# Fused attention, feed-forward and gated convolution: the next chunk's first scores move into the block of this chunk's last values

### Which function is being tuned?

```python
# q, k, v: (8 batches, 8 heads, 576, 64); attention inside chunks of 64 positions
scores = scale * q_c @ k_c.T ; attn = softmax(scores) ; x = attn @ v_c      # -> x (8, 576, 512)
# feed-forward with layer norm
xn = (x - mean(x)) / sqrt(var(x) + 1e-6) * g_ln
x  = x + max(xn @ w_ch1, 0) @ w_ch2                                        # 512 -> 2048 -> 512
# gated convolution
h   = max(x @ w_in, 0)                                                     # 512 -> 1024
c   = conv of three taps along the sequence, per feature, of h
out = (h * sigmoid(c)) @ w_out                                             # 1024 -> 512
```

### What does the change do?

The attention steps of a chunk move from steps 2 to 10 to steps 1 to 8. Values are now done at steps 2, 4, 6 and 8, each in one block with the scores of the group that follows, and at step 8 that is group 0 of the chunk after the next. The transposes are done at steps 1, 3, 5 and 7, and `keep_x` at step 1 in place of step 2. Scores of chunk 1, group 0, are done ahead of the loop. The layer norm's first sum and mean move two steps earlier, its squares' sum and variance one. `ln_hi` moves from the place of `prob` to that of `square`, because `prob` is now in use across the chunk boundary. The last attending chunk is written out behind the loop, as it has no scores to do at its step 8.

```diff
-SCORE_AT = {2 * g + 2: g for g in range(GP)}
-TURN_AT = {f + 1: g for f, g in SCORE_AT.items()}
-VALUE_AT = {f + 2: g for f, g in SCORE_AT.items()}
-KEEP_AT = 2
-SUM_AT, MEAN_AT, SQSUM_AT, VAR_AT = 10, 11, 12, 13
+VALUE_AT = {2 * g + 2: g for g in range(GP)}
+TURN_AT = {f - 1: g for f, g in VALUE_AT.items()}
+KEEP_AT = 1
+SUM_AT, MEAN_AT, SQSUM_AT, VAR_AT = 8, 9, 10, 12
...
-    ln_hi, ln_lo = at("ln_hi", [NT], F32R, prob_at), at("ln_lo", [NT], F32R, probT_at)
+    ln_hi, ln_lo = at("ln_hi", [NT], F32R, used[0]), at("ln_lo", [NT], F32R, probT_at)
...
+    def after(c, gl_):
+        return (c, gl_ + 1) if gl_ + 1 < GP else (c + 1, 0)
...
             load_w1(0)
             load_w2(0)
+            load_w1(1)
+            load_w2(1)
...
+            sp.wait_ge(value_done, 1)
+            load_group(1, 0)
-            for n in range(1, FT // PER_LOAD):
+            for n in range(2, FT // PER_LOAD):
...
-            with sp.Fori(1, NC) as c:
+            with sp.Fori(1, NC - 1) as c:
                 for gl_ in range(GP):
-                    load_group(c, gl_)
+                    load_group(*after(c, gl_))
+            for gl_ in range(1, GP):
+                load_group(NC - 1, gl_)
...
             def values_and_scores(c, gl_):
 
                 values_wait(c, gl_)
-                scores_wait(c, gl_ + 1)
+                scores_wait(*after(c, gl_))
                 by_quarters()
                 for p in range(8):
                     value_mm = value_pair(c, gl_, p)
-                    score_mm = score_pair(c, gl_ + 1, p)
+                    score_mm = score_pair(*after(c, gl_), p)
...
-            def chunk(j, attend):
+            def chunk(j, attend, score_next=False):
                 for f in range(FT):
-                    if attend:
-                        if f in VALUE_AT and f in SCORE_AT:
+                    if attend and f in VALUE_AT:
+                        if score_next or VALUE_AT[f] + 1 < GP:
                             values_and_scores(j + 1, VALUE_AT[f])
-                        elif f in VALUE_AT:
+                        else:
                             values(j + 1, VALUE_AT[f])
-                        elif f in SCORE_AT:
-                            scores(j + 1, SCORE_AT[f])
                     up(j, f)
                     if attend:
                         if f in TURN_AT:
...
             for _ in range(WARM):
                 nc.tensor.matmul(ps[:, ATT, 0:P], ident[:, :], ident[:, :], start=True, stop=True)
+            pe.wait_ge(std0_done, 1)
+            scores(1, 0)
             pe.wait_ge(xnl_done, GP)
-            with pe.Fori(0, NC - 1) as j:
-                chunk(j, True)
+            with pe.Fori(0, NC - 2) as j:
+                chunk(j, True, True)
+            chunk(NC - 2, True)
             chunk(NC - 1, False)
...
-                    if attend and f in SCORE_AT:
-                        exps(j + 1, SCORE_AT[f])
+                    if attend and f in VALUE_AT and (score_next or VALUE_AT[f] + 1 < GP):
+                        exps(*after(j + 1, VALUE_AT[f]))
                     relu_hi(j, f)
```

More of the change, by code:

```diff
@@ L97, in build @@
     k_sb = place("k_sb", [SLOTS, 4 * G2])
-    prob_at = used[0]
     prob = place("prob", [4 * G2])
@@ L285, in load_group @@
                 g = c * GP + gl_
-                if not (isinstance(c, int) and c == 0):
+                if not (isinstance(c, int) and g <= GP):
                     sp.wait_ge(value_done, g - SLOTS + 1)
@@ L399, in scores_wait @@
                 pe.wait_ge(landed, count)
-                if not isinstance(c, int):
+                if not (isinstance(c, int) and c == 0):
                     pe.wait_ge(sub_done, c * GP + gl_)
@@ L414, in turn @@
                 pe.wait_ge(prob_done, c * GP + gl_ + 1)
-                if isinstance(c, int):
+                if isinstance(c, int) and c == 0:
                     need(pe, probT_done, gl_ - 1)
@@ L453, in values_and_scores, with feature_mean @@
                     value_mm = value_pair(c, gl_, p)
-                    score_mm = score_pair(c, gl_ + 1, p)
+                    score_mm = score_pair(*after(c, gl_), p)
                 value_mm.then_inc(value_done, 1)
                 score_mm.then_inc(score_done, 1)
-            def feature_mean(c, n, done):
+            def feature_mean(c, n, done, score_next):
                 pe.wait_ge(lnl_done, (c - 1) * 2 + n)
+                if n == 1 and score_next:
+                    pe.wait_ge(sub_done, c * GP + GP + 1)
                 nc.tensor.matmul(ps_mean, ones[:, :], ln_hi[:, :], start=True, stop=False)
@@ L520, in chunk @@
                         if f == MEAN_AT:
-                            feature_mean(j + 1, 1, mean_done)
+                            feature_mean(j + 1, 1, mean_done, score_next)
                         if f == VAR_AT:
-                            feature_mean(j + 1, 2, var_done)
+                            feature_mean(j + 1, 2, var_done, score_next)
                 down(j, FT - 2)
@@ L651, in hi_of_sum, with chunk @@
                 nc.scalar.copy(ln_hi[:, :], ln_sum[:, :]).then_inc(lnh_done, 1)
-            def chunk(j, attend, split_weights=False, split_out=False):
+            def chunk(j, attend, score_next=False, split_weights=False, split_out=False):
                 for f in range(FT):
-                    if attend and f in SCORE_AT:
-                        exps(j + 1, SCORE_AT[f])
+                    if attend and f in VALUE_AT and (score_next or VALUE_AT[f] + 1 < GP):
+                        exps(*after(j + 1, VALUE_AT[f]))
                     relu_hi(j, f)
@@ L735, in _ @@
             first_hi(3)
-            chunk(0, True, split_weights=True)
-            with act.Fori(1, NC - 1) as j:
-                chunk(j, True)
+            exps(1, 0)
+            chunk(0, True, True, split_weights=True)
+            with act.Fori(1, NC - 2) as j:
+                chunk(j, True, True)
+            chunk(NC - 2, True)
             chunk(NC - 1, False, split_out=True)
@@ L814, in less_max @@
                 dve.wait_ge(max_done, g + 1)
-                need(dve, turn_done, g - 1 if isinstance(c, int) else g)
+                need(dve, turn_done, g - 1 if isinstance(c, int) and g <= GP else g)
                 nc.vector.tensor_tensor(by_pair(prob_at_group(c, gl_)[:, :]), by_pair(ps_score(c, gl_)), wide(largest),
@@ L884, in residual, with chunk @@
                     nc.vector.tensor_tensor(x_cur[:, d, :], ps_out(d), x_cur[:, d, :], ALU.add).then_inc(x2_done, 1)
-            def chunk(j, attend):
+            def chunk(j, attend, score_next=False):
                 for f in range(FT):
+                    score = attend and f in VALUE_AT and (score_next or VALUE_AT[f] + 1 < GP)
                     if attend:
@@ L890, in chunk @@
                             take_values(j + 1, VALUE_AT[f])
-                        if f in SCORE_AT:
-                            less_max(j + 1, SCORE_AT[f])
+                        if score:
+                            less_max(*after(j + 1, VALUE_AT[f]))
                         if f == MEAN_AT:
@@ L898, in chunk @@
                     if attend:
-                        if f in SCORE_AT:
-                            normalise(j + 1, SCORE_AT[f])
+                        if score:
+                            normalise(*after(j + 1, VALUE_AT[f]))
                         if f == MEAN_AT:
@@ L954, in _ @@
             first_lo(3)
-            with dve.Fori(0, NC - 1) as j:
-                chunk(j, True)
+            less_max(1, 0)
+            normalise(1, 0)
+            with dve.Fori(0, NC - 2) as j:
+                chunk(j, True, True)
+            chunk(NC - 2, True)
             chunk(NC - 1, False)
```

### Where does the old version spend its time?

How to read it: one execution, slowest core, us unless ns; L and a number is a source line. 1 busy time by engine, 2 the same in 40 slices (tenths; PEclk the granted TensorE clock), 3 DMA queues, 4 the chain that set the end, 5 groups by cost and what they waited for, 6 DMA issues and landing times.

```text
span 1311.8 us, 20615 instructions
## 1 busy us (share of the span) xinstructions
PE 1292.9 (99%) x8460; PEld 1100.9 (84%) x8460; DVE 675.0 (51%) x1012; ACT 384.6 (29%) x621; POOL 68.6 (5%) x73
## 2 busy tenths in 40 slices
PE   6899999999999999999999999999999999999999
PEld 5788888888888888888888888888999999989987
DVE  4654553544544545545445445113956656666661
ACT  3533212212312313213213213114733323333330
POOL 0433000000000000000000000402000000000000
PEclk9999999999999999999999999999999999999999
DMA  9120020110110110110120100311111101101001
GB/s 368 34 73 25 32 72 24 38 66 24 56 48 24 56 48 24 56 60 12 56 72 0 56 24 0 133 64 69 37 35 44 68 24 52 68 16 60 32 17 57
DMA packets 29102, 69.65 MB, mean 53 GB/s; under 512 B 2448, under 2 KB 2448, under 8 KB 28560
## 3 DMA queue, kind: packets, MB, share of 16 engines
q1 hardware_dynamic: 24320, 59.79, 12.9%
q10 hardware_dynamic: 4752, 9.44, 1.8%
HBM read 50.35 MB, written 18.87 MB: 53 GB/s over the span
## 4 chain that ended last, share of the span: by engine, by line
PE 98%; DVE 1%; ACT 0%; DMA 0%; issue 0%; SPq 0%
PE ps L380 31%; PE ps L382 30%; PE ps L381 30%; PE ps L430 2%; PE ps L394 1%; PE ps L420 1%; PE ps L550 1%; DMA k_sb<-in_kk 0%; PE ps L462 0%; PE ps L461 0%; PE ps L476 0%; DVE row_max L813 0%; PE ps L468 0%; ACT x_next L688 0%; DVE prob_first L816 0%
## 5 line engine op out<-in xcount | busy, mean ns | idle before, releaser
L877 DVE SCALAR_TENSOR_TENSOR hl<-ps,hh 128x512 fp32r<-128x512 f32 x144 | 99.5, 691 | 328.5 <-ACT hh L634 328.5
L380 PE MATMUL ps<-xnh,w1h 128*128 128x512 f32 x576 | 228.7, 397 | 0.3 <-issue 0.3
L380 PE MATMUL ps<-hh,w2h 128*128 128x512 f32 x576 | 227.5, 395 | 0.0
L382 PE MATMUL ps<-xnh,w1l 128*128 128x512 f32 x576 | 224.7, 390 | 0.0
L382 PE MATMUL ps<-hh,w2l 128*128 128x512 f32 x576 | 224.6, 390 | 0.0
L381 PE MATMUL ps<-xnl,w1h 128*128 128x512 f32 x576 | 224.5, 390 | 0.0
L381 PE MATMUL ps<-hl,w2h 128*128 128x512 f32 x576 | 224.2, 389 | 0.0
L634 ACT ACTIVATE hh<-ps 128x512 fp32r<-128x512 f32 x144 | 85.5, 594 | 417.2 <-PE ps L382 417.2
L380 PEld LDWEIGHTS ps<-xnh,w1h 128*128 128x128 f32 x576 | 108.1, 188 | 24.3 <-DVE xnl L931 0.4
L382 PEld LDWEIGHTS ps<-hh,w2l 128*128 128x128 f32 x576 | 108.1, 188 | 23.2
L382 PEld LDWEIGHTS ps<-xnh,w1l 128*128 128x128 f32 x576 | 108.1, 188 | 22.8
(11 more groups left out here) (104 smaller groups left out, 1842.9 us busy)
## 6 DMA issues: line engine op xcount, KB each, us to landing
qv_sb<-in_qv SPq DMA_DIRECT2D x34, 512.0 KB, 3.4
x_scratch<-x_cur ACTq DMA_DIRECT2D x9, 1024.0 KB, 4.3
y_raw<-x_scratch SPq DMA_DIRECT2D x8, 1152.0 KB, 5.6
out<-o_sb SPq DMA_DIRECT2D x36, 256.0 KB, 2.0
k_sb<-in_kk SPq DMA_DIRECT2D x34, 256.0 KB, 3.5
w_raw<-in_w SPq DMA_DIRECT2D x8, 1024.0 KB, 14.8
wi_raw<-in_w_in SPq DMA_DIRECT2D x1, 2048.0 KB, 7.5
wo_raw<-in_w_out SPq DMA_DIRECT2D x1, 2048.0 KB, 8.5
```

The lines of the kernel that those rows point to most:

```text
L380: nc.tensor.matmul(o, wh, xh, start=first, stop=False)
L382: return nc.tensor.matmul(o, wl, xh, start=False, stop=last)
L877: nc.vector.scalar_tensor_tensor(hl[:, f % RING, :], ps_hid(f), 0.0, hh[:, f % RING, :].bitcast(F32), ALU.max, ALU.subtract).then_inc(hl_d ...
```

### What were the times without the change?

| | |
|---|---|
| time, median of three (lowest to highest) | 1314.36 us (1313.01 to 1314.85) |
| profiled execution, first to last instruction | 1311.8 us (its own launch time is not listed apart) |
| TensorE busy, share of the span | 1292.9 us, 99% |
| TensorE share of the chain that ended last | 98% |
| VectorE, ScalarE, GpSimd busy | 675.0, 384.6, 68.6 us |
| granted TensorE clock, mean | 1.000 |

### What was predicted before the run?

The prediction took TensorE to bound the kernel, on the chain of waits for 98% of the span. Waits of 21.9 us plus 1.1 at the start, less 10.2 won, gave 12.8 us more: 1327.2 us, range 1320.5 to 1333.0.

### Did it help?

| | median us | lowest to highest |
|---|---|---|
| kernel before | 1314.61 | 1313.01 to 1314.92 |
| changed kernel | 1340.93 | 1339.98 to 1344.22 |

The account below looks back on a forecast made before the run.

Parts of the forecast that it names:

- the right sign: Whole kernel: slower, with chance 0.90; within 0.2% 0.04, faster by over 0.2% 0.06.
- A lone score block costs 1.27 us: TensorE, each of eight attending chunks: 1.73 us against about 0.46 for two ordinary slots; removing the blocks wins 10.2 us.
- the scores are nearly free inside the block of the last values: TensorE, merged block: scores expected to cost almost nothing, since they use the other quarters of the array.
- TensorE stands still 2.6 us in seven chunks and 3.65 us in the first: Steps 1 and 2: values wait for the probT copy behind ReLU and keep_x on ScalarE; 21.9 us lost.
- The scores of chunk 1, group 0, now ahead of the loop, cost 1.1 us: Ahead of the loop, where TensorE ends its warm-up as its input is ready: the moved block costs about 1.1 us.
- The strongest way to the other side: Steps 1 and 2: keep_x not in the copy's way, wait some 0.8 us a chunk, 6.4 in all; near 1311.7 us.
- Sum: Whole kernel: 21.9 + 1.1 - 10.2 = 12.8 us more, 1327.2 us.
- both its large terms: Whole kernel: 21.9 us lost to TensorE's waits, 10.2 us won from the removed lone score blocks.

### Why the forecast had the right sign and half the size

The main cause of the 26.3 us is one wait of TensorE in each of the eight attending chunks, and the clock that falls after it. The change puts the first transposes of a chunk's attention at step 1, where no down product follows them; the values that need their copy (ScalarE's, from PSUM to `probT`) are TensorE's next work, and on ScalarE that copy stands behind `keep_x`, which copies the chunk's new rows, 2048 columns, in 1.9 us. TensorE waits 2.71 us in most chunks (22.6 us in all eight), and behind each wait it runs at 1.2 GHz for some microseconds (granted clock 0.55 over 3.4 us in the chunk that was looked at). With the whole attention put one step later, so that a down product covers the copy, the kernel took 1304.85 us, 9.6 us less than the kernel before in the same series (1314.45 us). One chunk, by the distance from each to the next in the chain (the merged block is the one in which values and the next scores are interleaved):

| kernel | us a chunk | what the difference is |
|---|---|---|
| merged block, attention one step later, no wait | 95.20 | the lowest |
| changed, copy of `probT` put ahead of `keep_x` | 96.13 | 0.93 above the first row: the wait, 0.92 |
| before the change | 96.49 | 1.29 above the first row: the lone score block |
| changed, wait filled with eleven matmuls | 97.95 | 2.75 above the first row: the wait |
| changed | 99.66 | +1.71 above the filled one: the clock |

So a chunk pays -1.29 + 2.75 + 1.71 = 3.17 us more, 25.4 us in eight; the profiled executions differ by 27.4 us, and what is left is of the size of the later start of the chunks (1.5 us) and the longer wait in the first chunk (1.0 us).

Point by point:

- *A lone score block costs 1.27 us, and the scores are nearly free inside the block of the last values.* Right: 1.29 us a chunk. The kernel before shows it already in its merged blocks. From the last matmul ahead to the second behind such a block (timeline, TensorE, before) it is 1.75 us, and 1.73 us for the scores alone:

```profile
258.81 0.39 PE L382 MATMUL ps<-hh,w2l 128*128 128x512 f32 x1
259.13 0.27 PE L430 MATMUL ps<-probT,qv_sb 64*64 64x64 f32 x2
259.15 0.27 PE L394 MATMUL ps<-k_sb,qv_sb 64*64 64x64 f32 x2
...
260.23 0.50 PE L380 MATMUL ps<-xnh,w1h 128*128 128x512 f32 x1
260.56 0.39 PE L381 MATMUL ps<-xnl,w1h 128*128 128x512 f32 x1
```

  The Trainium skill, in "TensorEngine Tiling (Array Packing)", section "Tiling Modes", says that different tiles of the array can load weights and multiply in parallel. This trace agrees: 64 matmuls on four quarters take as long as 32 on two.
- *TensorE stands still 2.6 us in seven chunks and 3.65 us in the first, 21.9 us in all, because keep_x and the ReLU stand ahead of the copy.* Right: 2.71 us in the chunk shown, 3.7 us at the longest, 22.6 us in all. With the copy put ahead of `keep_x`, and nothing else moved, the wait was 0.92 us.
- *The scores of chunk 1, group 0, now ahead of the loop, cost 1.1 us.* Nearly right: in the profiled executions the first up product starts at 49.33 and not at 47.86, 1.5 us later; 0.7 us of that is already there at the second score block of the program (8.69 against 7.96), as the first inputs landed later in that execution.
- *The strongest way to the other side: keep_x does not stand in the way, the wait is 0.8 us and the time 1311.7 us.* The price was about right: with the copy of `probT` put ahead of `keep_x` the wait was 0.92 us and the time 1313.01 us. But the changed kernel does put `keep_x` in the way.
- *Sum: 21.9 of waits, 1.1 at the start, less 10.2 won, is 12.8 us more.* This is the step that failed. It added up waits as if idle time cost only itself, and left out, without a reason, what TensorE's clock does after it. With the wait filled by matmuls that do nothing useful, the mean granted clock went from 0.989 to 0.999, a chunk became 1.71 us shorter, and the kernel took 1328.53 us, 12.4 us less. With every term as measured, 22.6 us of waits, 1.5 us at the start, eight times 1.71 (13.7) us of clock, less eight times 1.29 (10.3) us won, the sum is 27.5 us, against 27.4 us between the profiled executions and 26.3 us between the medians. The forecast's sign was no luck, as both its large terms came out as stated; only the term for the clock was missing.

The Trainium skill, in "TensorE: Matmul & The Clock Gate", section "Part 1: The HAM clock gate", says that the array's clock has two levels and that it falls to the lower one when the array has been idle. The traces agree that the clock falls behind idle time: the granted clock was 0.55 behind the wait of 2.71 us, and 1.00 behind the same wait filled with matmuls and behind the one of 0.92 us. How long a wait it takes these runs leave open. What the fall cost was measured by filling the wait.

### What carries over to other kernels?

Where one engine bounds a kernel, look at each place where it hands a result to another engine and needs it back, and ask what work of its own lies between and what stands ahead of the copy in the other engine's order. Moving a step by one place can take the cover away: here `keep_x`, a copy of 1.9 us that was off the path before, became the longest part of a wait of 2.7 us, and with the attention one step later it was hidden again. And a new idle gap of TensorE is priced with the clock that may fall behind it: 2.75 us of waiting cost 4.46 us a chunk.

### What did the runs show of the hardware?

A wait of about the same length need not do the same to the clock. Near the start, ahead of the same eight matmuls, TensorE was idle for 1.99 us in the kernel before and in the one with the filled wait. In the first the matmuls took 1.16 us, and the granted clock of the stretch was 1.00 (timeline, then the table of stretches, kernel before):

```profile
36.24 1.16 PE L476 MATMUL ps<-square,ones 128*128 128x128 f32 x8 [1.99 <-ACT square L693]
```

```profile
36.20:39.50 3.30, 2.05 (x16) 1.86 (x16) 3.26 (x8) 2.33 (x5) 1.66 (x2) 1.00 0.49 192
```

In the second they took 2.08 us, and the granted clock of the stretch was 0.50 (timeline, then the table of stretches):

```profile
34.50 2.08 PE L490 MATMUL ps<-square,ones 128*128 128x128 f32 x8 [1.99 <-ACT square L708]
```

```profile
34.50:37.80 3.30, 3.30 (x15) 3.30 (x16) 2.15 (x6) 1.64 (x4) 0.74 (x2) 0.50 0.44 175
```

The same wait of 1.99 us stands ahead of the same matmuls in all five profiled executions. The eight matmuls behind it took 1.16 us in the changed kernel too, and 1.89 and 1.78 us in the two others.

All eight waits of 2.6 us or more in the changed kernel were followed by the lower clock: the mean granted clock was 0.77 to 0.90 in stretches of 11 to 17 us around each. None of the seven of about 0.9 us was, in the kernel with the copy of `probT` ahead of `keep_x`, nor the one of 1.95 us in its first chunk: 1.00 in stretches of 8 to 11 us around each. So waits of nearly 2 us went both ways. What decides it stays open; it was not tried.
